# Guard, write indices and start-up fillers in a fused attention, expert and feed-forward kernel

## The chip, the core and the metric

One core of a Trainium2 chip runs the whole program. The metric is the device time of one execution in microseconds; three executions of the kernel before took 903.16, 903.29 and 904.66 us, median 903.29. The profile is of a further execution.

## What is computed

q, k, v, a_re and a_im have the shape (4, 8, 768, 48): batch, heads, positions, head size. Each (batch, head) carries a complex state S:

```
mag = sqrt(a_re^2 + a_im^2);  a = (a_re, a_im) * min(mag, 0.999) / (mag + 1e-6)
S[t] = a[t] * S[t-1] + k[t] v[t]^T        (complex; k, v real)
y[t] = q[t] . Re S[t]
x    = y as (3072, 384)
tokens with x . w_skip > 0: e = argmax(x @ w_gate), x += p_e * relu(x @ w1[e]) @ w2[e]   (8 experts, 384 x 1024)
h = x @ w_in;  out = (h * tanh(softplus(h))) @ w_out                                     (384 x 2048 x 384)
```

## The kernel before

The program is a sequence of blocks. In each, the five queues (PE is TensorE, ACT is ScalarE, DVE is VectorE, POOL is GpSimd, SP is SyncE) run lists of instructions written out by hand, with semaphores between them. At the end of a block every engine issues a DRAIN, which lasts until its work is over, and a barrier of all engines follows. The order in each list is the order of issue. There is no planner.

**Attention** (function `attention`) works on 24 chunks of 128 positions, six for each batch. A closed form with logarithms, exponentials and angles takes the place of the recurrence inside a chunk. It holds for values of a in a range; DVE notes the lowest a_re and the highest log magnitude of each unit of chunks in the tile `seen` (`lowest`, `highest`). PE's `step(n)` makes the scores, transposes the next chunk's rotated q and k (`turn`), and sums y; `back(n)` transposes y back, ACT's `result(n)` copies it to `x_sb`, and SP stores six chunks at a time to `x_all`. PE closes the block with fillers (`keep_busy`, products whose result nobody reads). A product of this kind in 32-bit floats leaves two records in the trace, so five calls make ten.

**Step by step** (function `step_by_step`) holds the recurrence written as a loop of 768 steps, for inputs outside of the range. Its block first works out the guard on DVE: a minimum and a maximum over `seen`, two comparisons into `out_of`, a product on PE that sums over the 128 partitions (L910), and two more operations that write the integer `bad`. PE, ACT, SP and DVE wait for it, load it into a register (`value_load`, L898: a TENSOR_LOAD, a conversion and an assertion), and skip the loop with a branch where it is 0, as with these inputs.

**Routing** transposes x_sb, makes the logits, and sorts the tokens into pairs of tiles of 112 rows, each pair of one expert. It writes two tables of row numbers: for reading, and for writing back.

**Experts** runs a loop over the pairs, 8 here, one for each expert. PE: the first layer, the transposes of the next pair's rows (`turn`, L1586), the second layer. ACT and DVE split the hidden values, and between the pairs the next expert's weights, into a high and a low part (`w_hi`, `w_lo`), since products are made of three of reduced precision. POOL fetches and stores rows with indirect DMAs:

```
with pool.Fori(0, n) as t:
    pool.wait_ge(x_turned, t + 2)      # PE has transposed the pair before
    pool.wait_ge(kept, t + 2)          # DVE has copied it
    gather(t + 2)                      # id_read copy (L1471), two gathers (L1475)
    pool.tensor_copy(id_write[:], ...) # L1489
    pool.wait_ge(idw_ok, t + 1)
    for h in range(2): wait for y_ok, then scatter (L1495)
    pool.wait_ge(stored, t * 32 + 32)
```

When the last scatter has landed, SP loads the first rows for the feed-forward. PE fills the time with 28 calls (L1617).

**Feed-forward** works on 8 groups of three chunks. PE makes nine transposes (`turn`, L1799) for the first group, ACT copies them to x_hi and DVE makes x_lo, and then `first(i, j)` makes two 128-wide slices of the hidden layer, nine products each; ACT and DVE work out h * tanh(softplus(h)) in passes (L1702, L1706, L1710; L1753, L1755, L1761), split it (L1717, L1769), and `second(i, j)` sums the output two steps behind. `first(i, j + 2)` waits for L1761 of step j.

Of the kernel before, what the change touches and what calls it, by code (L numbers as in the profile page):

```python
# [14 lines left out]
P = 128  # L15
# [27 lines left out]

def attention(nc, ctx, qk, v, a_re, a_im, x_sb, x_all, x_saved, seen, ident, ones, causal):

    def sb(name, shape, dt=F32):
        return ctx.enter_context(nc.sbuf_tensor(name, shape, dt))
# [22 lines left out]
    g_mid = sb("g_mid", [UC, DM])  # L70
    g_both = sb("g_both", [UC, H, 2, D])
    tri_th = sb("tri_th", [P, P])
    full_th = sb("full_th", [P, P])
# [26 lines left out]
    score = sem("score"); masked = sem("masked"); y_sum = sem("y_sum"); y_ok = sem("y_ok")  # L100
    yT_ok = sem("yT_ok"); y_tr = sem("y_tr"); kv_sum = sem("kv_sum"); kv_read = sem("kv_read"); state_ok = sem("state_ok")
    CK = NC - 1

    def heads_of(ap):
# [36 lines left out]
    with nc.Block() as block:  # L141
# [83 lines left out]
        def _(sp):  # L225
# [54 lines left out]
            for n in range(NT):  # L280
                k, w = phase(n)
                if k == 2 and w < NU:
                    decay_rows(w)
                    if w + 3 < NU:
                        load_decay(w + 3)
                if n + 4 < NT:
                    load_qk(n + 4)
                if n + 2 < NT:
                    load_v(n + 2)
                if k == 0 and w < NU:  # L290
                    logr_rows(w)
                if n % NC == NC - 1:
                    sp.wait_ge(y_ok, n + 1)
                    sp.dma_start(tokens(x_all)[:, n - NC + 1:n + 1], x_sb[:, n - NC + 1:n + 1]).then_inc(x_saved, 16)

        @block.scalar
        def _(act):
# [131 lines left out]
            for n in range(NT):  # L429
# [68 lines left out]
                else:  # L498
# [9 lines left out]
                    columns(n)  # L508
            result(NT - 1)

        @block.vector
        def _(dve):
# [83 lines left out]
            def advance(n):  # L596
                if n % NC < CK:
                    add_kv(n)
                    carry_on(n)

            def rotate_q(n):
                if n < NT:
                    decay_qk(n)
                    turn_q(n)
# [19 lines left out]
            for n in range(NT):  # L624
# [29 lines left out]
                elif k == 0:  # L654
                    mask(n)
                    if w < NU:
                        log_mag(w)
                        wrap(s + 1)
                    advance(n)
                    rotate_q(n + 2)  # L660
                    if w < NU:
                        wrap(s + 2)
                        log_ratio(w)
                elif k == 1:
                    mask(n)
                    if w + 1 < NU:
                        tangent(w + 1)
                    advance(n)
                    if n == 3:
                        wrap(s + 2)  # L670
                    rotate_q(n + 2)
                    if w < NU:
                        highest(w)
                else:
                    mask(n)
                    advance(n)
                    rotate_q(n + 2)
                    if w + 1 < NU:
                        lowest(w + 1)
                        wrap(START[w + 1])  # L680

        @block.tensor
        def _(pe):
# [161 lines left out]
            for n in range(NT):  # L845
                step(n)
            back(NT - 1)
            keep_busy(5)

# [17 lines left out]

def step_by_step(nc, ctx, qk, v, a_re, a_im, x_sb, x_all, x_saved, seen, y_steps, ones):

# [7 lines left out]
    BH = B * H  # L877
    ext = sb("ext", [P, 2])
    out_of = sb("out_of", [P, 2])
    bad = sb("bad", [1, 1], I32)  # L880
    g = {n: sb(f"step_{n}", [D, BH, 1]) for n in ("q", "k", "ar", "ai")}
# [8 lines left out]
    ps = ctx.enter_context(nc.psum_tensor("ps_step", [P, 8, 512], F32))  # L890
    viol = sem("viol"); summed = sem("viol_sum"); bad_ok = sem("bad_ok"); chain = sem("chain_s"); loops = sem("loops")
    loaded = sem("step_in"); sq = sem("step_sq"); root = sem("step_root"); prod = sem("step_prod")
# [3 lines left out]

    def outside(eng):
        return eng.value_load(bad[0:1, 0:1], min_val=0, max_val=1)  # L898

    with nc.Block() as block:  # L900
        @block.tensor
        def _(pe):
            def keep_busy(times):

                for _ in range(times):
                    pe.matmul(ps[:, 5, 0:P], ones[:], ones[:], start=True, stop=True)

            keep_busy(4)
            pe.wait_ge(viol, 1)
            pe.matmul(ps[:, 4, 0:2], ones[:], out_of[:], start=True, stop=True).then_inc(summed, 1)  # L910
            keep_busy(6)
            pe.wait_ge(bad_ok, 1)
            with pe.If(outside(pe) > 0):
                pe.sem_inc(y_sum)
# [11 lines left out]
        def _(act):  # L926
            act.wait_ge(bad_ok, 1)
            with act.If(outside(act) > 0):
                with act.Fori(0, S) as n:
# [4 lines left out]
        def _(sp):  # L934
            sp.wait_ge(bad_ok, 1)
            with sp.If(outside(sp) > 0):
                sp.sem_inc(yrow_free)
# [32 lines left out]
        def _(dve):  # L970
# [7 lines left out]

            dve.tensor_reduce(ext[:, 0:1], seen[:, 0], AX.X, ALU.min)
            link(dve.tensor_reduce(ext[:, 1:2], seen[:, 1], AX.X, ALU.max))  # L980
            link(dve.tensor_scalar(out_of[:, 0:1], ext[:, 0:1], RE_LOW, None, ALU.is_lt))
            dve.tensor_scalar(out_of[:, 1:2], ext[:, 1:2], MAG_LOG_HIGH, None, ALU.is_gt).then_inc(viol, 1)
            dve.wait_ge(summed, 1)
            link(dve.tensor_reduce(ext[0:1, 0:1], ps[0:1, 4, 0:2], AX.X, ALU.add))
            dve.tensor_scalar(bad[:], ext[0:1, 0:1], 0.0, None, ALU.is_gt).then_inc(bad_ok, 1)
            dve.wait_ge(bad_ok, 1)

            STEPS = 15
# [36 lines left out]

            with dve.If(outside(dve) > 0):

# [387 lines left out]
def experts(nc, ctx, loads, x_all, tile_ids, tile_gates, first_i, ident):  # L1415
# [35 lines left out]
    with nc.Block() as block:  # L1451
# [16 lines left out]
        def _(pool):  # L1468
# [13 lines left out]
            with pool.Fori(0, n) as t:  # L1482

                pool.wait_ge(x_turned, t + 2)
                pool.sem_inc(ticks["pool"])
                pool.wait_ge(kept, t + 2)
                pool.sem_inc(ticks["pool"])
                gather(t + 2)
                pool.tensor_copy(id_write[:], tile_ids[1][0:TILE, bass.ds(t * 2, 2)]).then_inc(idw_ok, 1)  # L1489
                pool.wait_ge(idw_ok, t + 1)  # L1490
# [129 lines left out]
def feed_forward(nc, ctx, loads, x_all, out, ident):  # L1620
# [42 lines left out]
    with nc.Block() as block:  # L1663
# [121 lines left out]
        def _(pe):  # L1785
# [45 lines left out]
            for tt in range(GT):  # L1831
                turn(0, tt)
            for i in range(NG):
                for j in range(NP):
# [11 lines left out]
def program(nc, a_re, a_im, qk, v, w_route, w1, w2, w_in, w_out, out):  # L1846
    with ExitStack() as ctx:
# [9 lines left out]
        x_saved = ctx.enter_context(nc.semaphore("x_saved"))  # L1857
        seen = sb("seen", [P, 2, NU])
        y_steps = nc.dram_tensor("y_steps", (P, NT, DM), F32).ap()
        with ExitStack() as c:  # L1860
            cx = ExitStack()
            x_sb = cx.enter_context(nc.sbuf_tensor("x_sb", [P, NT, DM], F32, side="right"))
            with ExitStack() as c2:
                attention(nc, c2, qk, v, a_re, a_im, x_sb, x_all, x_saved, seen, ident, ones, causal)
            with ExitStack() as c2:
                step_by_step(nc, c2, qk, v, a_re, a_im, x_sb, x_all, x_saved, seen, y_steps, ones)
            loads = Weights(nc, c, w1, w2, w_in, w_out)
# [40 lines left out]
```

## Time and profile before

| | us |
|---|---|
| median of three executions | 903.29 |
| the profiled execution | 901.91 |
| its span, first to last instruction | 900.19 |
| PE busy | 849.0 (94%) |
| DVE busy | 580.2 (64%) |
| ACT busy | 524.3 (58%) |
| POOL busy | 159.7 (18%) |
| mean granted clock of PE | 0.987 |

The span is cut by the blocks: attention to about 274, step by step to 278, routing to 319.6, experts to 471.7, feed-forward to the end. All times are from the span's start. The granted clock is the share of full speed, 2.4 GHz, that PE was given; it is 1.00 or 0.50. "Idle before" in a row is the time for which the engine had nothing running ahead of it, and what ended it. Register, load, branch and DRAIN instructions don't count as busy, and stand in the view of a source line with the letter q behind the engine's name.

### The profile page before, as it was taken

The numbers are of one execution on the slowest core, as the hardware profiler recorded it, in microseconds if no ns is written. First come the engines' busy times: TensorE is split into PE (matmuls) and PEld (weight loads), VectorE is DVE, ScalarE is ACT, GpSimd is POOL, SyncE is SP. The second block draws the span as 40 slices with busy tenths as digits, with TensorE's granted clock in tenths as the row PEclk, the third lists the DMA queues.
The fourth block names the chain that finished last, engine by engine and source line by source line (L and its number), as shares of the span: only waits on it lengthen the run. The fifth ranks groups of instructions, "written<-read, shape, count | busy, mean of one in ns | idle before, by whom it ended". The sixth has DMA issues, their size and how long they took to land. (4 is left out here: it accounts for less than half of the span.)

```text
span 900.2 us, 15312 instructions
## 1 busy us (share of the span) xinstructions
PE 849.0 (94%) x5927; PEld 790.6 (88%) x5927; DVE 580.2 (64%) x836; ACT 524.3 (58%) x807; POOL 159.7 (18%) x165
## 2 busy tenths in 40 slices
PE   6779999999998979999998999999999999999998
PEld 4567778777886869999998999999999999999998
DVE  5786988888653867688634665555555555656553
ACT  7676878977543225555514556566555655555554
POOL 2542354334420033332320000000000000000000
PEclk9999999999999989999998999999999999999999
DMA  4432343312306055766531120000001000000000
GB/s 158 141 111 59 128 129 117 122 54 72 115 19 229 1 189 189 273 248 235 205 91 44 54 62 27 27 27 27 27 1 40 15 27 27 27 27 1 27 1 27
DMA packets 27239, 76.50 MB, mean 85 GB/s; under 512 B 3624, under 2 KB 16800, under 8 KB 25120
## 3 DMA queue, kind: packets, MB, share of 16 engines
q1 hardware_dynamic: 24864, 69.33, 22.7%
q0 software_dynamic: 2304, 6.20, 2.2%
q8 instruction: 48, 0.79, 0.4%
q14 instruction: 23, 0.19, 0.1%
HBM read 63.22 MB, written 12.19 MB: 84 GB/s over the span
## 5 line engine op out<-in xcount | busy, mean ns | idle before, releaser
L1761 DVE SCALAR_TENSOR_TENSOR tb<-tb,ps_ffn 128x384 f32<-128x384 f32 x128 | 65.2, 551 | 112.0 <-ACT tb L1710 112.0
L1789 PE MATMUL ps_ffn<-x_hi,w_ffn_hi 128*128 128x384 f32 x384 | 132.1, 344 | 5.4 <-DVE tb L1761 3.0
L1789 PE MATMUL ps_ffn<-w_ffn_hi,g_hi 128*128 128x384 f32 x384 | 132.1, 344 | 0.8 <-DVE g_lo L1769 0.8
L1791 PE MATMUL ps_ffn<-x_hi,w_ffn_lo 128*128 128x384 f32 x384 | 130.8, 341 | 0.0
L1790 PE MATMUL ps_ffn<-x_lo,w_ffn_hi 128*128 128x384 f32 x384 | 130.6, 340 | 0.0
L1791 PE MATMUL ps_ffn<-w_ffn_hi,g_lo 128*128 128x384 f32 x384 | 129.6, 338 | 0.0
L1790 PE MATMUL ps_ffn<-w_ffn_lo,g_hi 128*128 128x384 f32 x384 | 129.6, 337 | 0.0
L1706 ACT ACTIVATE tb<-tb 128x768 f32<-128x768 f32 x64 | 54.1, 846 | 90.8 <-DVE tb L1755 90.8
L1769 DVE TENSOR_TENSOR g_lo<-tb,g_hi 128x768 fp32r<-128x768 f32 x64 | 61.4, 959 | 58.4 <-ACT g_hi L1717 58.4
L1717 ACT ACTIVATE g_hi<-tb 128x768 fp32r<-128x768 f32 x64 | 54.2, 847 | 69.4 <-DVE tb L1761 69.4
L1789 PEld LDWEIGHTS ps_ffn<-x_hi,w_ffn_hi 128*128 128x128 f32 x384 | 73.0, 190 | 8.5 <-DVE tb L1761 5.4
L1098 DVE TENSOR_TENSOR w_lo<-w_raw,w_hi 128x768 fp32r<-128x768 f32 x64 | 57.0, 954 | 26.4 <-ACT w_hi L1091 26.4
L1789 PEld LDWEIGHTS ps_ffn<-w_ffn_hi,g_hi 128*128 128x128 f32 x384 | 72.1, 188 | 1.8 <-DVE g_lo L1769 1.1
L1790 PEld LDWEIGHTS ps_ffn<-x_lo,w_ffn_hi 128*128 128x128 f32 x384 | 73.1, 190 | 0.0
L1791 PEld LDWEIGHTS ps_ffn<-x_hi,w_ffn_lo 128*128 128x128 f32 x384 | 72.9, 190 | 0.0
L1790 PEld LDWEIGHTS ps_ffn<-w_ffn_lo,g_hi 128*128 128x128 f32 x384 | 72.2, 188 | 0.0
L1791 PEld LDWEIGHTS ps_ffn<-w_ffn_hi,g_lo 128*128 128x128 f32 x384 | 72.1, 188 | 0.0
L373 ACT ACTIVATE qkT<-ps_att 96x512 f32<-96x512 f32 x96 | 50.9, 591 | 31.1 <-PE ps_att L730 31.1
L1091 ACT ACTIVATE w_hi<-w_raw 128x768 fp32r<-128x768 f32 x64 | 48.6, 834 | 33.7 <-PE ps_moe L1580 33.7
L1702 ACT ACTIVATE tb<-ps_ffn 128x384 f32<-128x384 f32 x128 | 57.2, 479 | 11.1 <-PE ps_ffn L1791 11.0
L1755 DVE SCALAR_TENSOR_TENSOR tb<-tb 128x768 f32<-128x768 f32 x64 | 61.3, 958 | 2.2
L1578 PE MATMUL ps_moe<-xe_hi,w_hi 128*128 128x224 f32 x192 | 54.0, 281 | 2.1 <-DVE xe_lo L1531 2.1
(225 smaller groups left out, 1848.0 us busy)
## 6 DMA issues: line engine op xcount, KB each, us to landing
w_raw<-w_in SPq DMA_DIRECT2D x16, 1536.0 KB, 6.5
qk<-qk_in SPq DMA_DIRECT2D x24, 384.0 KB, 3.3
v<-v_in SPq DMA_DIRECT2D x24, 192.0 KB, 3.4
x_all<-x_sb SPq DMA_DIRECT2D x4, 1152.0 KB, 4.6
xg<-x_all SPq DMA_DIRECT2D x24, 192.0 KB, 2.7
out<-ob SPq DMA_DIRECT2D x24, 192.0 KB, 1.9
re<-a_re_in SPq DMA_DIRECT2D x7, 576.0 KB, 4.0
im<-a_im_in SPq DMA_DIRECT2D x7, 576.0 KB, 5.0
```

What stands on the lines that cost most here:

```text
L373: act.activation(qkT[n % 2][:, u % 2, 4 * (u // 2):4 * (u // 2) + 4, :], psT[(n * 4 + u) % 3][0:2 * D].rearrange("p (h t) -> p h t", h=4), ...
L1098: dve.tensor_tensor(quarter(lo, i), quarter(raw, i), quarter(hi, i).bitcast(F32), ALU.subtract).then_inc(done, 1)
L1578: pe.matmul(out_ap, l_hi, r_hi, start=start, stop=False)
L1702: act.activation(tb[j % TB][:, f], psH[j % 2][:, f], ACT.Exp).then_inc(e_ok, 1)
L1706: act.activation(tb[j % TB][:], tb[j % TB][:], ACT.Ln, bias=1.0, scale=0.5).then_inc(ln_ok, 1)
L1717: act.activation(g_hi[j % GB][:], tb[j % TB][:], ACT.Copy).then_inc(hi_ok, 1)
L1755: dve.scalar_tensor_tensor(t[:], t[:], 2.0, t[:], ALU.add, ALU.mult).then_inc(n_ok, 1)
L1761: dve.scalar_tensor_tensor(t[:, f], t[:, f], 1.0, psH[j % 2][:, f], ALU.subtract, ALU.mult)\
L1769: dve.tensor_tensor(g_lo[j % GB][:], tb[j % TB][:], g_hi[j % GB][:].bitcast(F32), ALU.subtract)\
L1789: pe.matmul(out_ap, l_hi, r_hi, start=start, stop=False)
L1790: pe.matmul(out_ap, l_hi, r_lo, start=False, stop=False)
L1791: return pe.matmul(out_ap, l_lo, r_hi, start=False, stop=stop)
```

## The change

The guard moves into the attention block: DVE's first four operations behind chunk 21 (`limits`), the product behind PE's step 22, the last two behind chunk 23 (`verdict`). Each of SP, ACT, DVE and PE loads `bad` in that block, PE ahead of its closing fillers, which are eight calls now for five. The second block has the branches alone, and no fillers. POOL copies id_write at the head of its loop. The feed-forward's PE makes nine filler calls behind its first transposes.

```diff
@@ attention
+    CHECK = NT - 3
+    def load_outside(eng, name):
+        eng.wait_ge(bad_ok, 1)
+        outside[name] = eng.value_load(bad[0:1, 0:1], min_val=0, max_val=1)
@@ sync: for n in range(NT)
+                if n == NT - 1:
+                    load_outside(sp, "sp")
                 if n % NC == NC - 1:
                     sp.wait_ge(y_ok, n + 1)
@@ scalar
             result(NT - 1)
+            load_outside(act, "act")
@@ vector
+            def limits():
+                dve.wait_ge(low_ok, NU)
+                dve.wait_ge(high_ok, NU)
+                dve.tensor_reduce(ext[:, 0:1], seen[:, 0], AX.X, ALU.min).then_inc(ext_ok, 1)
+                dve.tensor_reduce(ext[:, 1:2], seen[:, 1], AX.X, ALU.max).then_inc(ext_ok, 1)
+                dve.wait_ge(ext_ok, 2)
+                dve.tensor_scalar(out_of[:, 0:1], ext[:, 0:1], RE_LOW, None, ALU.is_lt)
+                dve.tensor_scalar(out_of[:, 1:2], ext[:, 1:2], MAG_LOG_HIGH, None, ALU.is_gt).then_inc(viol, 1)
+            def verdict():
+                dve.wait_ge(summed, 1)
+                dve.tensor_reduce(ext[0:1, 0:1], psP[0:1, 0:2], AX.X, ALU.add).then_inc(ext_ok, 1)
+                dve.wait_ge(ext_ok, 3)
+                dve.tensor_scalar(bad[:], ext[0:1, 0:1], 0.0, None, ALU.is_gt).then_inc(bad_ok, 1)
...
+                if n == CHECK:
+                    limits()
+                if n == NT - 1:
+                    verdict()
+            load_outside(dve, "dve")
@@ tensor
             for n in range(NT):
                 step(n)
+                if n == CHECK + 1:
+                    pe.wait_ge(e_ok, NT)
+                    pe.wait_ge(th_frac, NT)
+                    pe.wait_ge(viol, 1)
+                    pe.matmul(psP[:, 0:2], ones[:], out_of[:], start=True, stop=True).then_inc(summed, 1)
             back(NT - 1)
-            keep_busy(5)
+            load_outside(pe, "pe")
+            keep_busy(8)
@@ step_by_step, tensor (act, sp and dve alike; dve also loses the six operations)
-            keep_busy(4)
-            pe.wait_ge(viol, 1)
-            pe.matmul(ps[:, 4, 0:2], ones[:], out_of[:], start=True, stop=True).then_inc(summed, 1)
-            keep_busy(6)
-            pe.wait_ge(bad_ok, 1)
-            with pe.If(outside(pe) > 0):
+            with pe.If(outside["pe"] > 0):
@@ experts, gpsimd
             with pool.Fori(0, n) as t:
+                pool.tensor_copy(id_write[:], tile_ids[1][0:TILE, bass.ds(t * 2, 2)]).then_inc(idw_ok, 1)
                 pool.wait_ge(x_turned, t + 2)
...
                 gather(t + 2)
-                pool.tensor_copy(id_write[:], tile_ids[1][0:TILE, bass.ds(t * 2, 2)]).then_inc(idw_ok, 1)
                 pool.wait_ge(idw_ok, t + 1)
@@ feed_forward, tensor
             for tt in range(GT):
                 turn(0, tt)
+            for _ in range(9):
+                pe.matmul(psH[1][:, 0, 0:P], ident[:], ident[:], start=True, stop=True)
```

The tiles `seen`, `ext` and `out_of` are allocated in the attention's scope now, and `bad` in the program's.

## Rows read from the trace of the kernel before

**Rows 1.** The page: busy time, share of the span, instructions

```profile
PE 849.0 (94%) x5927; PEld 790.6 (88%) x5927; DVE 580.2 (64%) x836; ACT 524.3 (58%) x807; POOL 159.7 (18%) x165
```

**Rows 2.** Timeline, PE then DVE, from attention's end: start, length, instruction, idle before

```profile
271.96 0.60 PE L737 MATMUL ps_att<-ident,yT 112*128 112x112 f32 x4 [0.69 <-ACT yT L381]
272.40 1.29 PE L825 MATMUL ps_att<-causal,ident 128*128 128x128 f32 x10
...
274.95 0.28 PE L910 MATMUL ps_step<-out_of,ones 128*128 128x2 f32 x2
275.10 1.58 PE L906 MATMUL ps_step<-ones 128*128 128x128 f32 x12
278.07 1.50 PE L1241 MATMUL ps_route<-ident,x_sb 128*128 128x128 f32 x12 [1.39 <-PEq L900]
...
273.98 0.16 DVE L979 TENSOR_REDUCE ext<-seen 128x1 f32<-128x9 f32 x1 [5.11 <-PEq L141]
```

**Rows 3.** Source line L141, attention's closing barrier: nanoseconds least/median/most, first and last start

```profile
L141 PEldq DRAIN  x1: 1693/1693/1693, 272.0 to 272.0; - x1
```

**Rows 4.** Source line L898, the loads of `bad`

```profile
L898 PEldq TENSOR_LOAD <-bad x1: 1127/1127/1127, 275.6 to 275.6; - x1
```

**Rows 5.** Source lines L1026 and L900, DVE's branch and its DRAIN

```profile
L1026 DVEq COMPARE_BRANCH  x1: 73/73/73, 277.1 to 277.1; - x1
...
L900 DVEq DRAIN  x1: 64/64/64, 277.7 to 277.7; - x1
```

**Rows 6.** Timeline, PE and ACT, at the start of the feed-forward

```profile
463.81 6.41 PE L1617 MATMUL ps_moe<-ident 128*128 128x128 f32 x56
...
471.79 1.18 PE L1799 MATMUL ps_ffn<-ident,xg 128*128 128x128 f32 x9 [1.57 <-PEq L1451]
...
475.11 0.69 PE L1789 MATMUL ps_ffn<-x_hi,w_ffn_hi 128*128 128x384 f32 x1 [2.15 <-DVE x_lo L1747]
...
485.74 0.44 PE L1789 MATMUL ps_ffn<-x_hi,w_ffn_hi 128*128 128x384 f32 x1 [1.31 <-DVE tb L1761]
...
481.27 0.49 ACT L1702 ACTIVATE tb<-ps_ffn 128x384 f32<-128x384 f32 x1 [2.39 <-PE ps_ffn L1791]
```

**Rows 7.** Stretches: length, busy by engine, then the granted clock, DMA share, GB/s

```profile
238.84:242.25 3.41, 2.03 (x29) 1.79 (x30) 1.37 (x2) 1.19 (x2) 3.41 (x4) 1.00 0.00 0
242.25:245.67 3.42, 3.42 (x19) 3.42 (x19) 1.38 (x2) 0.00 (x1) 0.72 (x1) 0.50 0.46 121
474.36:481.19 6.83, 6.08 (x19) 6.09 (x20) 0.69 (x2) 0.49 (x1) 0.00 (x0) 0.50 0.22 72
481.19:484.40 3.21, 3.21 (x19) 2.92 (x17) 1.52 (x2) 1.48 (x3) 0.00 (x0) 1.00 0.00 0
```

**Rows 8.** Timeline, DVE, the mask of chunk 22

```profile
259.75 1.52 DVE L569 TENSOR_TENSOR att<-ps_att,causal 128x512 f32<-128x512 f32 x2 [1.15 <-PE ps_att L753]
```

**Rows 9.** Source line L1449, PE's register loads in the experts' block

```profile
L1449 PEldq TENSOR_LOAD <-first_i x16: 294/302/314, 319.9 to 444.6; - x16
```

**Rows 10.** Experts: POOL's timeline and groups, landing time, PE and DVE beside it

```profile
339.02 3.25 POOL L1471 COPY id_read<-tile_ids 112x2 int32 x1 [8.47 <-DVE xn L1535]
...
358.90 0.40 POOL L1471 COPY id_read<-tile_ids 112x2 int32 x1 [4.39 <-DMA x_all<-yk,id_write]
...
361.40 0.94 POOL L1475 DMA_INDIRECT xg<-x_all,id_read  x1 [0.31 <-issue]
...
465.45 0.95 POOL L1495 DMA_INDIRECT x_all<-yk,id_write  x1 [0.67 <-issue]
...
L1489 POOL COPY id_write<-tile_ids 112x2 int32 x8 | 1.5, 191 | 0.0
...
xg<-x_all,id_read POOLq DMA_INDIRECT x2, 5.6
...
369.89 0.74 PE L1586 MATMUL ps_moe<-ident,xg 112*128 112x112 f32 x6
...
363.03 3.56 DVE L1098 TENSOR_TENSOR w_lo<-w_raw,w_hi 128x768 fp32r<-128x768 f32 x4 [3.77 <-ACT w_hi L1091]
```

More of the change, by code:

```diff
@@ L41, in tokens, with attention @@
     return rows[0:B * S].rearrange("(t p) n -> p t n", p=P)
-def attention(nc, ctx, qk, v, a_re, a_im, x_sb, x_all, x_saved, seen, ident, ones, causal):
+def attention(nc, ctx, qk, v, a_re, a_im, x_sb, x_all, x_saved, bad, ident, ones, causal):
     def sb(name, shape, dt=F32):
@@ L71, in attention @@
     g_both = sb("g_both", [UC, H, 2, D])
+    seen = sb("seen", [P, 2, NU])
+    ext = sb("ext", [P, 2])
+    out_of = sb("out_of", [P, 2])
     tri_th = sb("tri_th", [P, P])
@@ L101, in attention @@
     yT_ok = sem("yT_ok"); y_tr = sem("y_tr"); kv_sum = sem("kv_sum"); kv_read = sem("kv_read"); state_ok = sem("state_ok")
+    ext_ok = sem("ext_ok"); viol = sem("viol"); summed = sem("viol_sum"); bad_ok = sem("bad_ok")
     CK = NC - 1
+    CHECK = NT - 3
+    outside = {}
+    def load_outside(eng, name):
+        eng.wait_ge(bad_ok, 1)
+        outside[name] = eng.value_load(bad[0:1, 0:1], min_val=0, max_val=1)
     def heads_of(ap):
@@ L846, in _ @@
                 step(n)
+                if n == CHECK + 1:
[3 more added lines that the diff above has]
+                    pe.matmul(psP[:, 0:2], ones[:], out_of[:], start=True, stop=True).then_inc(summed, 1)
             back(NT - 1)
-            keep_busy(5)
+            load_outside(pe, "pe")
+            keep_busy(8)
+    return outside
 E_N, F1 = 8, 1024
@@ L865, with step_by_step @@
 CLAMP = 1e9
-def step_by_step(nc, ctx, qk, v, a_re, a_im, x_sb, x_all, x_saved, seen, y_steps, ones):
+def step_by_step(nc, ctx, qk, v, a_re, a_im, x_sb, x_all, x_saved, outside, y_steps, ones):
     def sb(name, shape, dt=F32):
@@ L877, in step_by_step @@
     BH = B * H
-    ext = sb("ext", [P, 2])
-    out_of = sb("out_of", [P, 2])
-    bad = sb("bad", [1, 1], I32)
     g = {n: sb(f"step_{n}", [D, BH, 1]) for n in ("q", "k", "ar", "ai")}
@@ L890, in step_by_step @@
     ps = ctx.enter_context(nc.psum_tensor("ps_step", [P, 8, 512], F32))
-    viol = sem("viol"); summed = sem("viol_sum"); bad_ok = sem("bad_ok"); chain = sem("chain_s"); loops = sem("loops")
+    chain = sem("chain_s"); loops = sem("loops")
     loaded = sem("step_in"); sq = sem("step_sq"); root = sem("step_root"); prod = sem("step_prod")
@@ L895, in step_by_step @@
     YB = BH * D // 512
-    def outside(eng):
-        return eng.value_load(bad[0:1, 0:1], min_val=0, max_val=1)
     with nc.Block() as block:
@@ L902, in _ @@
         def _(pe):
-            def keep_busy(times):
-                for _ in range(times):
-                    pe.matmul(ps[:, 5, 0:P], ones[:], ones[:], start=True, stop=True)
-            keep_busy(4)
-            pe.wait_ge(viol, 1)
-            pe.matmul(ps[:, 4, 0:2], ones[:], out_of[:], start=True, stop=True).then_inc(summed, 1)
-            keep_busy(6)
-            pe.wait_ge(bad_ok, 1)
-            with pe.If(outside(pe) > 0):
+            with pe.If(outside["pe"] > 0):
                 pe.sem_inc(y_sum)
@@ L926, in _ @@
         def _(act):
-            act.wait_ge(bad_ok, 1)
-            with act.If(outside(act) > 0):
+            with act.If(outside["act"] > 0):
                 with act.Fori(0, S) as n:
@@ L934, in _ @@
         def _(sp):
-            sp.wait_ge(bad_ok, 1)
-            with sp.If(outside(sp) > 0):
+            with sp.If(outside["sp"] > 0):
                 sp.sem_inc(yrow_free)
@@ L977, in link @@
                 dve.wait_ge(chain, done[0])
[L979 to L986, printed above, removed]
             STEPS = 15
@@ L1024, in step @@
                 dve.tensor_copy(yrow[:].rearrange("o (j n) -> o j n", j=YB), ps[0:1, 0:YB]).then_inc(y_row, 1)
-            with dve.If(outside(dve) > 0):
+            with dve.If(outside["dve"] > 0):
                 dve.sem_inc(prod)
@@ L1857, in program @@
         x_saved = ctx.enter_context(nc.semaphore("x_saved"))
-        seen = sb("seen", [P, 2, NU])
+        bad = sb("bad", [1, 1], I32)
         y_steps = nc.dram_tensor("y_steps", (P, NT, DM), F32).ap()
@@ L1863, in program @@
             with ExitStack() as c2:
-                attention(nc, c2, qk, v, a_re, a_im, x_sb, x_all, x_saved, seen, ident, ones, causal)
+                outside = attention(nc, c2, qk, v, a_re, a_im, x_sb, x_all, x_saved, bad, ident, ones, causal)
             with ExitStack() as c2:
-                step_by_step(nc, c2, qk, v, a_re, a_im, x_sb, x_all, x_saved, seen, y_steps, ones)
+                step_by_step(nc, c2, qk, v, a_re, a_im, x_sb, x_all, x_saved, outside, y_steps, ones)
             loads = Weights(nc, c, w1, w2, w_in, w_out)
```

## The prediction

> **What bounds the kernel now.** The page first [rows 1]: TensorE (PE) works in 94% of the span, so time is won where PE stands still or its clock is low. The change touches three places; at each I read the timeline, then the sequencers' own instructions, then the clock by stretch.
>
> At the end of attention PE's last real work, the transposes of L737, starts at 271.96; routing's first transpose starts at 278.07 [rows 2]. What lies between belongs to no result: fillers, the guard's small VectorE (DVE) operations from 273.98 on, its product at 274.95, and sequencer work. Attention's closing barrier opens when the last engine's DRAIN is over. PE's runs from 272.0 for 1.69 us, so to 273.7 [rows 3]; the next block's first instruction is at 273.98, so a barrier costs 0.28. From 275.6 the engines load `bad` (1.13 us on PE) [rows 4], then convert, assert and branch. DVE's branch is at 277.1, its DRAIN only at 277.7 [rows 5], and routing begins 0.97 us after that branch.
>
> In the experts PE is the bound, and GpSimd (POOL) must fetch and store rows in time. At the feed-forward's start PE stands idle for 1.57 us, makes nine transposes (471.79, 1.18 us), and stands idle again until 475.11 for x_lo [rows 6], which hangs on a table load and six small operations of ACT and DVE. The granted clock is 0.50 from 474.36 to 481.19 (1.2 GHz) and 1.00 (2.4 GHz) after that [rows 7]: the first products all run at the low rate.
>
> **Part 1: the guard.** From the end of PE's DRAIN to routing is 273.7 to 278.07, 4.37 us. The barrier (0.28) and the stretch from DVE's branch on (0.97) stay, 1.25 together. So 3.12 us go: six DVE operations, both filler groups, the wait for `bad` and its load.
>
> Added: (a) four DVE operations behind chunk 21. The product at 274.95 had waited for the same four since 273.98 [rows 2], so they take at most 0.97 us; DVE idles 1.15 before the mask at 259.75, the one that follows them [rows 8]. Hidden; up to 0.97 if that idle time were gone. (b) The guard's product in step 22, two PE records. It stands at 274.95 and the next filler at 275.10 [rows 2], where fillers are 0.11 apart: 0.14 us with what it displaces. PE runs without a gap there, so all of it counts (bounds 0 and 0.4). (c) The verdict behind mask(23), and DVE's and SP's loads. PE's last transposes need that mask, so `bad` is on its way before 271.96. Behind SP's new wait only the last store is queued, which must wait for a copy made after those transposes. Nothing, with up to 0.3 if SP were still loading. (d) ACT's load stands behind its last copy, which begins when the transposes are over, 272.6: done by 274.1 even at 1.13 + 0.4 us.
>
> (e) So PE decides. Its load stands between the last transposes and the fillers, so the fillers wait for it. Such a load took PE 0.30 us in the experts' block [rows 9] and 1.13 here, where four engines load at once and the last store of x_sb is under way. In its new place PE has neither, so I take 0.30; convert and assert add about 0.4 (1.13 us from 275.6 leaves that much to a branch at 277.1). The fillers begin at 272.7. Eight calls make sixteen records (five made ten [rows 2]). Fifty-six took 6.41 us [rows 6], so they are (6.41 - 0.27)/55 = 0.112 us apart: over at 272.7 + 15 x 0.112 + 0.3 = 274.7. The DRAIN ends 1.0 us later than it did. Part 1: 3.12 - 1.0 - 0.14 = **2.0 us**. With 1.13 us for the load it is 1.2; if the load cost PE nothing, 2.7.
>
> A rule weighs against this part. The first row is DVE's own: its branch takes 0.07 us, yet its DRAIN starts 0.6 us after it [rows 5], so something stalls behind a taken branch. The Trainium skill ("Runtime: NRT & Kernel Launch", section "Instruction fetch mechanics") says that a taken branch to a place outside the two pages held forces a fetch before execution goes on. By that rule the stall stays in the new block too, as my 0.97 us has it; the trace agrees that there is one. Should the 3 us of work ahead of the branch have hidden a part of it, that is rival 2.
>
> **Part 2: write indices ahead of the gather.** The copy of L1489 (0.19 us) leaves its place behind the gathers and follows the wait for the last stores, ahead of the waits for x_turned and kept and of the id_read copy. It issues no DMA. In the tile of 358.90, id_read took 0.40 us and in that of 339.02 3.25 us [rows 10]: DVE's w_lo operations hold such a copy until they are over. id_write now takes that wait, to 359.3, and id_read follows at about 359.6 and the gathers 0.4 us later than now. Their second half is issued at 361.40 and lands 5.6 us later (median), 367.0; PE wants it at 369.89 [rows 10]. Slack 2.9, of which 0.4 is used, in each tile behind the first. With no slack seven tiles would lose 2.8 us.
>
> A gain could only be at the tail, where the first scatter need not wait for the copy. But the last scatter, 465.45, starts 0.67 us behind the end of the first [rows 10], and in between POOL waits for DVE's second yk, which no copy moves; the feed-forward's loads wait for that scatter. Part 2: **0** (bounds 0.3 gained, if the first scatter's rows leave the queue earlier, and 0.3 lost).
>
> **Part 3: nine calls behind the first transposes.** Eighteen records, 18 x 0.112 = 2.0 us behind 472.97: over at about 475.0, when x_lo comes; the products start at 475.11 or 0.1 later. Of two idle stretches, 1.57 and 2.15 us, only the first stays. At 278.07 an idle stretch of 1.39 us between full-width work ended without a fall [rows 2, 7]. I take the clock as held.
>
> Its worth: 19 products ran in 6.08 us at 0.50, 0.32 apart; at 1.00, 19 in 3.21, 0.17 to 0.18 apart [rows 7]. ACT's second exponential waits for 18 of them and began at 481.27, 6.16 us behind 475.11. At full clock: 17 x 0.177 + 0.34 + 0.1 = 3.45, so 2.7 us earlier. That is the path: ACT and DVE go on from it to L1761, for which PE idles 1.31 us ahead of 485.74 [rows 6], and everything behind moves with it. The size hangs on how long the clock is low: 6.83 us here, 3.42 at 242.25 [rows 7], where it would be 3.42 x (1 - 0.177/0.32) = 1.5. Over several executions I take **2.2** (bounds 0 and 2.8).
>
> **Sum.** 2.0 + 0 + 2.2 = 4.2 us. The profiled execution took 901.91 (its span and 1.7 around it): 897.7. The median shown, 903.29, lies 1.4 above it, and I carry that over: **899.1 us**.
>
> **Rivals.**
> 1. *The clock falls all the same.* For: at 242.25 it fell after a stretch in which PE was idle for about the same 1.4 us [rows 7]. Against: that work was on few rows and columns, and 278.07. Only part 1 is left: 901.3.
> 2. *The sequencers pay at the branch what they save at the load*, by rows 5: the stall grows by what ran ahead of it, and PE's load takes 1.13. Against: the branch led to the same place before. Part 1 comes to nothing: 903.3 - 2.2 = 901.1.
> 3. *Both*: 903.3, no change. (That the guard is not worked out earlier can't be: its inputs are complete before chunk 21.)
> 4. *The lock makes it slower.* If id_read, now second, came behind DVE's next w_lo group, 363.03 to 366.59 [rows 10], the second gather would be issued at 366.6 + 2.1 = 368.7 and land at 374.3, 4.4 us after PE wants it, in six tiles: 26 us, about 925. It decides from an id_read later than 363.0; I have 359.6.
>
> **Chances.** Forecast 0.66 (own range 897.9 to 900.7), rival 1 0.14, rival 2 0.10, rival 3 0.08, rival 4 0.02. A measurement tells 0.2%, 1.8 us, from no change. Faster by more (below 901.5) are the forecast and most of rivals 1 and 2: 0.85. Within: 0.13. Slower: 0.02. The range runs from 897.2 (2.7 + 0.3 + 2.8 = 5.8 off the median, rounded up) to 901.8, which takes in rivals 1 and 2 and leaves out 3 and 4.
>
> **What would show it.** Part 1: DVE's six operations before 270, PE's load near 0.3 us, its fillers over near 274.8, routing's first transpose near 276.1. Wrong, if from the barrier to routing takes over 1.5 us. Part 2: id_write ahead of id_read, each gather 0.3 to 0.5 us later against its tile, no wait of PE for xg behind tile 0, the last scatter unmoved. Part 3: clock 1.00 through the start, ACT's second exponential 3.5 us behind the first product. Wrong, if the clock is 0.50 there, or the fillers end behind x_lo.

## The result and the profile after

| | before | after |
|---|---|---|
| median of the comparison, us | 904.21 | 896.50 |
| lowest and highest | 899.56 to 906.44 | 893.38 to 898.96 |
| profiled span | 900.19 | 894.5 |

The ratio is 0.9914, with a 95% interval of 0.9894 to 0.9934: 7.8 us faster (6.0 to 9.6). The forecast was a gain of 4.2 us to 899.1, with a range of 897.2 to 901.8. The measured 896.5 lies below that range, and the most that the bounds of its terms add up to (5.8 us; the range's lower end is 6.1 below 903.3) is less than the smallest gain in the interval. One execution of the kernel before took 1053.73 us; it counts in the median of 904.21 and is left out of the ratio and of the highest time. Single executions of either kernel differ by up to 7 us. Much of that lies in attention, where the low stretches of the clock fall differently each time: in the traces of this study its last transposes start anywhere from 270.7 to 276.7 us. So the parts below are read from starts inside the traces, and the totals only bound them.

The page of the kernel after, busy time (answers [rows 1]):

```profile
PE 845.0 (94%) x5931; PEld 787.5 (88%) x5931; DVE 580.9 (65%) x836; ACT 523.7 (59%) x807; POOL 159.6 (18%) x165
```

TensorE (PE) has four records more and 4.0 us less to do. Only 0.7 us of that lies in the feed-forward's start, where the held clock makes the products short but eighteen filler records are added. From ACT's second exponential there to the end, where nothing was edited, PE's busy time went from 412.1 to 409.3 us. That is the first sign of a term that the sum did not have.

Timeline of the kernel after, PE, at step 22 (start, length, instruction):

```profile
267.44 0.39 PE L837 MATMUL ps_att<-qkT,state 96*48 96x128 f32 x4
267.76 0.38 PE L885 MATMUL ps_att<-out_of,ones 128*128 128x2 f32 x2
268.00 2.03 PE L787 MATMUL ps_att<-qkT 96*128 96x128 f32 x16
```

The guard's product stands 0.32 us behind the group before it, and the scores (L787) 0.24 behind the product. In the kernel before, the scores of that step (L753) stood 0.32 behind the same group, so the product costs 0.24 us.

The same view, PE at attention's end, and DVE's last two guard operations (answers [rows 2]):

```profile
270.68 0.14 DVE L626 TENSOR_REDUCE ext<-ps_att 1x1 f32<-1x2 f32 x1
270.85 0.14 DVE L628 TENSOR_SCALAR bad<-ext 1x1 int32<-1x1 f32 x1
...
273.95 0.60 PE L771 MATMUL ps_att<-ident,yT 112*128 112x112 f32 x4 [0.69 <-ACT yT L394]
274.82 2.05 PE L859 MATMUL ps_att<-causal,ident 128*128 128x128 f32 x16 [0.27 <-issue]
278.07 1.50 PE L1256 MATMUL ps_route<-ident,x_sb 128*128 128x128 f32 x12 [1.20 <-PEq L936]
```

From the last transposes to routing's first is 278.07 - 273.95 = 4.12 us, where it was 6.11. `bad` is written 3 us before the last transposes.

Source lines of the kernel after: the loads of `bad`, the drains at attention's closing barrier, DVE's branch and its next DRAIN (answers [rows 3 to 5]; nanoseconds least, median, most, then starts):

```profile
L113 SPq TENSOR_LOAD <-bad x1: 493/493/493, 271.0 to 271.0; - x1
L113 DVEq TENSOR_LOAD <-bad x1: 552/552/552, 271.0 to 271.0; - x1
L113 PEldq TENSOR_LOAD <-bad x1: 495/495/495, 274.0 to 274.0; - x1
L113 ACTq TENSOR_LOAD <-bad x1: 475/475/475, 274.6 to 274.6; - x1
...
L152 PEldq DRAIN  x1: 1993/1993/1993, 274.9 to 274.9; - x1
L152 ACTq DRAIN  x1: 8/8/8, 275.4 to 275.4; - x1
...
L1041 DVEq COMPARE_BRANCH  x1: 73/73/73, 277.1 to 277.1; - x1
...
L936 DVEq DRAIN  x1: 55/55/55, 277.7 to 277.7; - x1
```

PE's DRAIN ends at 276.9, about 1.5 us after ACT's began: the eight fillers set the barrier now. The 0.6 us between DVE's branch and its DRAIN is still there. PE's load took 0.50 us where one in the experts takes 0.30 [rows 9].

Timeline at the start of the feed-forward, and two windows of it (length, busy by engine, clock, DMA share, GB/s; answer [rows 6, 7]):

```profile
470.96 1.23 PE L1814 MATMUL ps_ffn<-ident,xg 128*128 128x128 f32 x9 [1.57 <-PEq L1466]
472.02 2.17 PE L1849 MATMUL ps_ffn<-ident 128*128 128x128 f32 x18
474.28 0.45 PE L1804 MATMUL ps_ffn<-x_hi,w_ffn_hi 128*128 128x384 f32 x1
...
477.71 0.49 ACT L1717 ACTIVATE tb<-ps_ffn 128x384 f32<-128x384 f32 x1 [1.07 <-PE ps_ffn L1806]
...
471.00:475.00 4.00, 3.92 (x31) 3.66 (x32) 1.49 (x3) 2.46 (x4) 0.00 (x0) 1.00 0.41 126
475.00:481.00 6.00, 5.79 (x34) 5.47 (x32) 1.52 (x2) 2.13 (x4) 0.00 (x0) 1.00 0.05 16
```

The second idle stretch is full, the clock is 1.00 throughout, and ACT's second exponential comes 3.43 us behind the first product instead of 6.16.

Timeline of POOL in a middle tile (answers [rows 10]):

```profile
357.96 0.50 POOL L1499 COPY id_write<-tile_ids 112x2 int32 x1 [4.28 <-DMA x_all<-yk,id_write]
358.40 0.17 POOL L1486 COPY id_read<-tile_ids 112x2 int32 x1
359.41 0.96 POOL L1490 DMA_INDIRECT xg<-x_all,id_read  x1 [0.83 <-POOL id_read L1486]
```

The first copy took 0.50 us, where id_read had taken 0.40 in that place, and the second began while it ran.

**The span cut at eight starts.** The table gives, for both kernels and all experiments, the distances between: A, PE's last transposes of attention; R, routing's table load on ACT; T0, T1, T7, the first, second and eighth `turn` of the experts; F, the feed-forward's table load; X, its second exponential on ACT; and the last instruction. Each is the difference of two starts in one trace, in us; X to end goes to the start of the last instruction, those of the sequencers counted.

| kernel | A to R | R to T0 | T0 to T1 | T1 to T7 | T7 to F | F to X | X to end |
|---|---|---|---|---|---|---|---|
| before | 6.07 | 41.81 | 16.00 | 102.03 | 33.88 | 9.52 | 418.87 |
| after | 4.08 | 41.80 | 15.16 | 102.01 | 33.92 | 6.79 | 416.73 |
| e1_before_again | 6.07 | 41.78 | 16.03 | 102.01 | 33.93 | 9.52 | 418.92 |
| e2_after_again | 4.08 | 42.07 | 15.16 | 102.01 | 33.90 | 6.79 | 416.70 |
| e3_guard_only | 4.08 | 41.82 | 15.03 | 102.01 | 33.91 | 8.30 | 416.76 |
| e4_fillers_only | 6.06 | 41.76 | 16.14 | 102.03 | 33.91 | 6.83 | 418.93 |
| e5_after_old_addresses | 4.08 | 41.76 | 14.91 | 102.03 | 33.90 | 6.83 | 418.91 |
| e6_before_up_64 | 6.07 | 41.75 | 15.71 | 102.01 | 33.89 | 8.22 | 417.04 |
| e7_after_up_32 | 4.08 | 41.93 | 15.05 | 101.99 | 33.91 | 6.84 | 419.36 |
| e8_write_indices_only | 6.07 | 41.77 | 15.81 | 102.03 | 33.93 | 9.38 | 418.94 |
| e9_seven_calls_more | 5.64 | 41.75 | 15.75 | 102.01 | 33.90 | 6.79 | 416.68 |
| e10_calls_ahead_of_load | 2.86 | 41.70 | 15.07 | 102.01 | 33.92 | 6.79 | 416.73 |
| e11_calls_behind_first_turn | 4.08 | 41.71 | 16.10 | 103.93 | 33.94 | 6.78 | 416.71 |
| e12_both | 2.86 | 41.82 | 15.91 | 104.54 | 33.91 | 6.79 | 416.69 |

Four columns differ between before and after: 1.99, 0.84, 2.73 and 2.14 us, together 7.7. Two of them, T0 to T1 and X to end, were in no term of the prediction.

### The profile page after: what moved, and what is told of

The parts are those of the page before. It is cut to its first block and busy times, and to the rows that moved or that the text cites. A ratio compares the mean times of both kernels' runs of the same rounds, so it can differ in the third digit from the quotient of the medians.

```text
span 894.5 us, 15322 instructions
## 1 busy us (share of the span) xinstructions
PE 845.0 (94%) x5931; PEld 787.5 (88%) x5931; DVE 580.9 (65%) x836; ACT 523.7 (59%) x807; POOL 159.6 (18%) x165
## 3 DMA queue, kind: packets, MB, share of 16 engines
q0 software_dynamic: 2304, 6.20, 2.2%
## 5 line engine op out<-in xcount | busy, mean ns | idle before, releaser
L1804 PE MATMUL ps_ffn<-x_hi,w_ffn_hi 128*128 128x384 f32 x384 | 130.0, 339 | 3.8 <-DVE tb L1776 3.7
L1806 PE MATMUL ps_ffn<-x_hi,w_ffn_lo 128*128 128x384 f32 x384 | 129.0, 336 | 0.0
```

Source lines behind the costliest of these rows:

```text
L1804: pe.matmul(out_ap, l_hi, r_hi, start=start, stop=False)
L1806: return pe.matmul(out_ap, l_lo, r_hi, start=False, stop=stop)
```

## The experiments

### Both kernels once more

Edit: none.

> The kernel before once more, beside the others of this call. It separates two theories on the 2.1 us that the changed kernel gained inside the feed-forward, behind its first exponentials, where nothing was edited (its 384-column products follow each other by 0.1747 us on average there, those of before by 0.1760). Theory A (the program: its tiles lie 64 bytes lower): here again 0.1760, and from the second exponential to the end 418.9 us. Theory B (the chip, or the execution): here what the changed kernel shows in this call, 0.1747 and 416.8 us. Ratio 1.000 by both, and its interval shows what a comparison of equal kernels can tell.

> The changed kernel once more, beside the one of before on the same chip. Theory A: pitch 0.1747 us, ratio 0.991 to 0.993. Theory B: the pitch of this call's e1, and a ratio of 0.994 to 0.995 (2.0 us of the guard and 2.7 of the clock, 4.7 of 903, and what luck in the clock adds). A third theory, C: the clock's low stretches cost the kernel before more on average than the one profile shows; then the pitches agree and the ratio is still near 0.992.

Measured: 0.9989 (0.9972 to 1.0006) and 0.9936 (0.9911 to 0.9961), the latter 5.8 us (3.5 to 8.0). The columns repeat to 0.05 us except R to T0 of the second (0.27). X to end is again 418.9 for the one and 416.7 for the other on the same chip: theory A, and what the columns show belongs to the kernels. A total is good to about 2 us.

### One part of the change at a time

e3_guard_only leaves the copy of id_write behind the gather and takes the nine feed-forward calls out:

```diff
             with pool.Fori(0, n) as t:
-                pool.tensor_copy(id_write[:], ...)
...
                 gather(t + 2)
+                pool.tensor_copy(id_write[:], ...)
...
-            for _ in range(9):
-                pe.matmul(psH[1][:, 0, 0:P], ident[:], ident[:], start=True, stop=True)
```

> The guard's part alone (write indices and feed-forward as before). From the start of PE's last transposes of attention to routing's first: 4.1 us for 6.1. At the start of the feed-forward the clock falls to 0.50 and ACT's second exponential starts some 6.2 us behind PE's first product. Forecast's step: 2.0 us, ratio 0.9978. Theory A adds 2.1 (the tiles lie as in the changed kernel): 0.9955, pitch 0.1747.

e4_fillers_only is the kernel before with those nine calls added:

```diff
             for tt in range(GT):
                 turn(0, tt)
+            for _ in range(9):
+                pe.matmul(psH[1][:, 0, 0:P], ident[:], ident[:], start=True, stop=True)
```

> The nine filler calls of the feed-forward alone, all else as before. The clock stays at 1.00, the second exponential starts 3.5 us behind the first product; attention to routing 6.1 us. Forecast's step: 2.2 us (2.7 where the low stretch would have been 6.8 us), ratio 0.9970 to 0.9976. By A the pitch is 0.1760 (tiles as before). By C the gain is over 3 us: 0.9965 or less.

e8_write_indices_only is the kernel before with the copy moved:

```diff
             with pool.Fori(0, n) as t:
+                pool.tensor_copy(id_write[:], ...)
...
                 gather(t + 2)
-                pool.tensor_copy(id_write[:], ...)
```

> The write indices' part alone, all else as before. Forecast's step: nothing, ratio 1.000 (bounds 0.3 us either way): id_write waits for DVE's w_lo in id_read's place, gathers about 0.1 to 0.4 us later in their tile, no wait of PE for xg behind tile 0; from the routing's table load to the feed-forward's 193.7 us as before. A rival for the 0.8 us that the changed kernel gained in that stretch: this part did it, then 192.9 here; by A1 it was the addresses, then 193.7 here.

Measured: 0.9951 (0.9929 to 0.9972), 0.9988 (0.9970 to 1.0007) and 0.9989 (0.9961 to 1.0017). By the columns the calls give 2.7 us in F to X and nothing elsewhere; the copy gives nothing (102.03, 33.93); the guard part gives 1.99 in A to R, and with it come both unforeseen gains, 0.97 in T0 to T1 and 2.1 in X to end, though nothing of the guard runs there. In e3 F to X is 8.30 instead of 9.52 without any calls: its low stretch there was 3.4 us long, not 6.8. So the calls are worth 2.7 us or 1.5, as the clock falls. The totals of e4 and e8 can't be told from 1.000: here the columns decide, not the totals.

### Where the tiles lie

The change gives up the 72-byte tile `seen` in the outer scope and puts the 4-byte `bad` there, so every tile allocated after it on that side lies 64 bytes lower; the feed-forward's weights, allocated from the other side, don't move. Each of the next three kernels adds one unused tile and changes nothing else: e5 is after with 64 bytes behind `bad`, e6 is before with 64 bytes behind `seen`, e7 is after with 32 bytes behind `bad`:

```diff
+        spare = sb("spare", [P, 16])   # e5 and e6; [P, 8] in e7
```

> The changed kernel with one unused tile of 64 bytes in each partition behind bad, so that x_hi, g_hi and all tiles behind it lie where the kernel before has them (x_hi0 at 32608, in the changed kernel at 32544). Theory A1 (the addresses make the products faster): pitch back at 0.1760 us, second exponential to end 418.9 for 416.7, time 2.2 us above the changed kernel's. Theory A2 (something else that the guard's part changed, such as where the code lies): 0.1747 and 416.7 as in the changed kernel.

> The kernel before with the unused tile of 64 bytes behind seen, so that its tiles lie 64 bytes higher (x_hi0 at 32672), nothing else changed. If what counts is the place within 128 bytes (96 before, 32 in the changed kernel, here 32 again), the second exponential to the end takes 416.7 us for 418.9, and the kernel is 2.2 to 3.0 us (0.9967 to 0.9976) faster with no other edit. If only lower is faster, or by A2, 418.9 and ratio 1.000.

> The changed kernel with 32 bytes more, so x_hi0 at 32576, at 64 within 128. It tells whether the place within 64 bytes counts as well. If the gain comes from lying 64 bytes apart from the feed-forward's weights (both at 96 before), this is between the two: 416.7 to 418.9. If a start at a multiple of 64 is best, below 416.7.

Source lines of the feed-forward's third product of the second layer (nanoseconds least, median, most; first and last start in us), in before, after, e5, e6 and e7:

```profile
L1791 PE MATMUL ps_ffn<-w_ffn_hi,g_lo x384: 332/337/343, 489.7 to 897.1; 128*128 128x384 f32 x192
```

```profile
L1806 PE MATMUL ps_ffn<-w_ffn_hi,g_lo x384: 332/338/339, 486.1 to 891.3; 128*128 128x384 f32 x192
```

```profile
L1806 PE MATMUL ps_ffn<-w_ffn_hi,g_lo x384: 332/337/343, 482.6 to 890.0; 128*128 128x384 f32 x192
```

```profile
L1791 PE MATMUL ps_ffn<-w_ffn_hi,g_lo x384: 332/336/339, 489.6 to 895.2; 128*128 128x384 f32 x192
```

```profile
L1806 PE MATMUL ps_ffn<-w_ffn_hi,g_lo x384: 335/338/342, 486.3 to 894.1; 128*128 128x384 f32 x192
```

From the first to the last is 407.4, 405.2, 407.4, 405.6 and 407.8 us. A median duration of one product does not show it; the distance over a long stretch of equal work does. By the starts of neighbouring 384-column products (distances over 250 ns left out) the mean pitch, the time from one product to the next, is 175.97, 174.72, 175.97, 174.79 and 176.23 ns. The tile x_hi lies at 96, 32, 96, 32 and 64 bytes past a multiple of 128. So the gain follows the address and not the code: the new kernel at old addresses loses it, the old kernel moved up by 64 bytes has most of it (X to end 417.04), and a third position is slightly worse than the old.

Taken by layer, the pitch shows that this is not one effect of the place within 128 bytes:

| kernel | x_hi at | first layer, ns | second layer, ns |
|---|---|---|---|
| before | 32608 | 175.9 | 176.0 |
| after | 32544 | 173.4 | 175.5 |
| e5_after_old_addresses | 32608 | 175.9 | 176.0 |
| e6_before_up_64 | 32672 | 176.0 | 173.3 |
| e7_after_up_32 | 32576 | 176.5 | 175.8 |

In after and in e6 every feed-forward tile that moved lies at the same place within 128 bytes, and yet the products of the first layer are the faster ones in after, and those of the second layer in e6. All seven traces with the addresses of after have 173.4 to 173.5 in the first layer; e6 is a single trace. So the address decides, but its remainder by 128 alone does not say which products gain.

The totals, 0.9944 (0.9916 to 0.9972), 0.9985 (0.9958 to 1.0011) and 0.9946 (0.9919 to 0.9973), are too wide to tell 2 us. The first and second layers together have 2304 such products, so 1.25 ns each would make 2.9 us, where 2.1 to 2.2 are measured. Product by product, after against before, distances between two products of one layer are 3.0 us shorter in sum, those from one layer to the other 0.1 longer, and those over 240 ns, mostly waits of PE, 0.8 longer: faster products wait somewhat longer for the other engines. All tiles on that side move together, so which of them matters, and by what mechanism, stays open; a place at a multiple of 128 was not tried.

### An instruction fetch beside a gather

In the stretch T0 to T1, POOL issues the two halves of a gather at the same moments in both kernels, 8.4 and 9.8 us behind T0, but PE's `turn` had to wait 2.51 us for it before and 1.02 after. Timelines of PE, before and after:

```profile
335.84 0.79 PE L1586 MATMUL ps_moe<-ident,xg 112*128 112x112 f32 x6 [2.51 <-DMA xg<-x_all,id_read]
```

```profile
334.99 0.79 PE L1601 MATMUL ps_moe<-ident,xg 112*128 112x112 f32 x6 [1.02 <-DMA xg<-x_all,id_read]
```

The DMA queues in the window 328.2 to 334.6, while the gather is under way (packets, MB, share of 16 engines), before and after:

```profile
q1 hardware_dynamic: 272, 1.78, 68.0%
q0 software_dynamic: 122, 0.33, 16.0%
q8 instruction: 1, 0.02, 0.9%
```

```profile
q1 hardware_dynamic: 272, 1.77, 66.8%
q0 software_dynamic: 128, 0.34, 18.4%
q14 instruction: 1, 0.01, 0.5%
```

The gather has 128 packets (q0). All of them start within the window in after, and six come later in before, where a q8 packet falls among them. q8 carries 48 packets and 0.79 MB in the whole span. The Trainium skill ("Runtime: NRT & Kernel Launch", section "Instruction fetch mechanics") says that a sequencer refills in blocks of 16 KiB, 256 instructions, by its own DMA, mostly hidden. The trace agrees on the size: 0.79 MB in 48 packets are 16 KiB each. If it is this packet that holds the gather back, one of them was not hidden here.

e9_seven_calls_more gives PE in the guard part of the new kernel the number of filler calls of the old (15):

```diff
             load_outside(pe, "pe")
-            keep_busy(8)
+            keep_busy(15)
```

> The kernel after, with 15 instead of 8 filler calls behind TensorE's guard load: TensorE's code ahead of the experts is then as long as before the change. Theory A (the 0.85 us of the second gather come from an instruction fetch of TensorE that falls into it): the fetch's packet moves from 16.4 us to about 13.4 us behind the experts' first turn, and the stretch from the first turn to the second goes from 15.16 us back to about 16.0 us. Theory B (the earlier address load on the engines, or the order of the queues, makes the gather early): the stretch stays at 15.0 to 15.2 us wherever the fetch lies. By either the seven calls (7 x 0.26 us) make the gap between attention and routing longer by up to 1.8 us, so the median should be 1.5 to 2.8 us over the kernel after by A, 0.5 to 1.9 us by B; the segment decides, not the total.

Measured: 0.9945 (0.9923 to 0.9968); A to R +1.56, T0 to T1 15.75. Its DMA queues in the same window of that stretch (330.6 to 337.0), and its wait:

```profile
q0 software_dynamic: 126, 0.34, 18.0%
q8 instruction: 1, 0.02, 1.0%
```

```profile
337.93 0.79 PE L1601 MATMUL ps_moe<-ident,xg 112*128 112x112 f32 x6 [2.16 <-DMA xg<-x_all,id_read]
```

By the starts of the packets, q8's came 13.1 us behind T0 again (before: 13.1; after: 16.4), so q8 moves with PE's code, and 0.6 us of the 0.84 were lost. Theory A holds, for 0.6 rather than 0.85; the 0.25 left over is no more than the traces within one of the two groups below differ by. Over all traces of the table the order is clean: a q8 packet between 11.5 and 13.5 us behind T0 goes with a stretch of 15.7 to 16.1, one at 16.0 or later with 14.9 to 15.2. That the packet itself holds the gather back is read from this coincidence; no run moved the packet without also moving PE's code.

### Can more be had in the same way?

e10_calls_ahead_of_load moves the fillers of attention's end:

```diff
             back(NT - 1)
+            keep_busy(4)
             load_outside(pe, "pe")
-            keep_busy(8)
```

> The kernel after, with four filler calls ahead of TensorE's guard load and none behind it. Theory A (the drain at the attention's end, 1.99 us in the trace of after, waits for the eight calls behind the load): the drain begins when four calls (1.0 us from 274.82) are through, the routing's table load comes about 1.0 us earlier, gap 4.08 to about 3.0 us. Theory B (another engine's load or drain sets the barrier): gap 3.9 to 4.1 us, nothing gained. TensorE's code is eight instructions shorter, so the fetch should stay behind the second gather and that stretch at 15.0 to 15.2 us. Total by A 1 us under the kernel after, by B the same.

e11_calls_behind_first_turn covers the first idle stretch of the experts, whose products run at the low clock:

```diff
             turn(0)
+            for _ in range(9):
+                pe.matmul(psH[1][:, 0, 0:P], ident[:], ident[:], start=True, stop=True)
```

> The kernel after, with nine filler calls (18 matmuls) behind the experts' first turn, where TensorE idles 2.1 us before its first product and the granted clock is low for 6.8 us from 320.8 us. Theory A (as at the feed-forward's start, the idle stretch brings the clock down and the calls hold it): no low stretch there, first product without idle before it, stretch from first to second turn 15.16 to about 13 us, less what the fetch of TensorE's now 18 instructions later code takes back (up to 0.85 us): 13.0 to 13.9 us, total 1.3 to 2.2 us under the kernel after. Theory B (the second gather or the down projection's weights bound this stretch, not the products): TensorE waits the gained time for xg or weights instead, stretch 14.8 to 15.2 us, total unchanged.

e12_both has the two edits.

> Both together: the four calls ahead of the guard load with none behind, and the nine calls behind the experts' first turn. Theory A (the two are in different stages and add up): gap about 3.0 us and stretch from first to second turn 13.0 to 13.9 us, total 2.3 to 3.2 us under the kernel after. Theory B (each is swallowed by a wait behind it): total within 0.5 us of the kernel after.

Measured: 0.9908 (0.9881 to 0.9934), 0.9965 (0.9942 to 0.9988) and 0.9944 (0.9914 to 0.9975). The timeline of e10:

```profile
276.68 0.60 PE L771 MATMUL ps_att<-ident,yT 112*128 112x112 f32 x4 [0.69 <-ACT yT L394]
277.12 1.07 PE L859 MATMUL ps_att<-causal,ident 128*128 128x128 f32 x8
279.54 1.28 ACT L1237 ACT_TABLE_LOAD   x1 [1.73 <-PEq L936]
```

The four calls run while PE's sequencer loads `bad`, the other four are gone, and the routing comes 1.22 us earlier than in after: theory A, and 0.2 more than it said. PE's DRAIN now ends at 278.2 and SP's at 278.4, so PE is no longer the last. This is the best kernel of the study by its columns; its total, 0.9908, can't be told from 0.9914 and 0.9936 of after.

e11 is slower than after by its columns (2.9 us, T0 to T7); the totals overlap. Its PE and its clock:

```profile
316.45 0.77 PE L1601 MATMUL ps_moe<-ident,xg 112*128 112x112 f32 x6 [1.88 <-PEq L1197]
317.05 2.19 PE L1607 MATMUL ps_moe<-ident 128*128 128x128 f32 x18
319.32 0.37 PE L1593 MATMUL ps_moe<-xe_hi,w_hi 128*128 128x224 f32 x1
...
332.55 1.38 PE L1601 MATMUL ps_moe<-ident,xg 112*128 112x112 f32 x6 [4.93 <-DMA xg<-x_all,id_read]
...
320.00:329.90 9.90, 7.62 (x69) 7.43 (x67) 7.89 (x13) 2.18 (x4) 6.11 (x4) 1.00 0.73 281
329.90:336.70 6.80, 4.15 (x16) 4.00 (x17) 1.97 (x3) 2.73 (x4) 0.39 (x1) 0.50 0.09 24
```

The calls did hold the clock, and the first products ran at 1.00. But here the second gather sets the next turn, as theory B had it. PE now waits 4.93 us for it. In that idle stretch the clock falls, and the products behind it pay: T1 to T7 is 1.9 us longer, which neither theory expected. T0 to T1 is 16.10, not the 14.8 to 15.2 of theory B. The calls also lengthened PE's code, and the q8 packet, 11.5 us behind T0, falls between the gather's issue and its landing again, though ahead of its first packet (12.7). e12_both has the 1.22 us at attention's end and a loss in the experts too (T1 to T7 2.5 us longer). In it the clock fell all the same at 316.8, while the calls ran, for 3.4 us, and once more in the wait for the gather; so the calls did not hold the clock in each trace.

## Why the prediction was wrong, and where it was right

**What failed** is the step "The change touches three places", from which the sum takes its three terms: all else was put at nothing without a reason. Two effects lie outside of the three places.

1. *Term left out, 2.1 us, shown.* The prediction counted instructions, waits and queues of each moved step, but not that moving `seen` and `bad` shifts the addresses of all tiles behind them, although the description of the change names the move. In the feed-forward's long run the products follow each other 1.25 ns closer on average, most of it in the first layer. [Rows 1] had 94% of the span at PE, so 0.5% of the 417 us behind X is worth as much as either idle stretch that I worked out.
2. *Term left out, 0.84 us; shown that it goes with PE's code length, argued that the fetch is the cause.* Seven filler calls fewer moved an instruction fetch of PE out of the second gather. The prediction had that very wait in reach: it followed POOL's copies to the gathers, but took the landing time as a constant 5.6 us [rows 10]. It worked out the slack of 2.9 us for the tiles behind the first; the wait of 2.51 us at T1 stands in none of its rows.

**Part 1, the guard: forecast 2.0, measured 1.75** (1.99 in A to R, less 0.24 for the product). The steps one by one: (a) the four DVE operations ran in the idle time before the mask; they cost nothing. (b) The product cost 0.24 us, not 0.14: the records around it are farther apart than fillers are among themselves. The bound of 0.4 held it. (c) `bad` was ready 3 us early. (d) ACT's drain began 1.4 us before PE's ended. (e) PE's load took 0.50 instead of 0.30, and the fillers ended 2.92 us behind the last transposes instead of 2.74. From DRAIN's end to routing it is 1.18 us, forecast 1.25. Rival 2 is out: the 0.6 us behind the branch neither grew nor shrank.

**Part 2, the write indices: forecast 0, measured 0** within 0.05 us in each column behind T1. The gathers were to be 0.3 to 0.5 us later; from the third turn on they are issued 0.11 to 0.14 later behind the turn before them, in after and in e8 alike, so that step was mis-sized by a factor of about three; the slack made it cost nothing either way. In the tile shown the two copies end 0.61 us after the wait, where e3 has one copy of 0.58. The wait for DVE's w_lo operations, the lock of rival 4, is paid once, by whichever copy comes first, and the second adds next to nothing. Rival 4 needed an id_read later than 363.0 in that tile, and had 358.4. The last scatter, forecast unmoved, goes at 464.62 with 1.45 us of waiting for DVE's yk: a faster way to the first scatter is lost in that wait.

**Part 3, the calls: forecast 2.2** as a mean of 1.5 and 2.7; measured 2.73 against a low stretch of 6.8 us, and 1.4 to 1.5 against one of 3.4 (e3 and e6, without calls, against 6.8 with them). In the five traces without the calls (before, e1, e3, e6, e8) the low stretch is 6.8 us three times and 3.4 twice, and F to X is 2.2 us longer on average than with them, so the mean of 2.2 held. Rival 1 is out: none of the nine traces with the calls has a low stretch there. One support for that is not where the prediction cites it: [rows 7] have no stretch at 278.07, but the trace of before does show a clock of 1.00 from 276.38 to 279.79.

**The account.** 1.75 + 0.84 + 2.14 and 2.2 to 2.7 make 6.9 to 7.5 us. The two measurements, 7.8 (6.0 to 9.6) and 5.8 (3.5 to 8.0), hold that. The second would hold the forecast's 4.2 as well, so it is the columns that show the terms left out. Without those two it is 4.0 to 4.5, where the forecast was.

## What to carry to other kernels

Ask of each change also what it moves without naming it: the addresses of all tiles allocated later, and, as the runs suggest, the place in time of each engine's instruction fetches. Where one engine is busy for 90% of the span, a shift of 0.5% in its pitch is worth as much as an idle stretch closed. Before an idle stretch is filled to hold the clock, find what ends the stretch behind it: in the feed-forward it was the products, and the calls gave 1.5 to 2.7 us; in the experts it was a gather, and with them the loop took 2.9 us longer. To compare such edits, cut the span at a few fixed starts: most of these distances repeat to 0.05 us where totals scatter by several.

## What the runs showed of the hardware

- Products of 384 columns followed each other at 173.4 ns in the first layer and 175.5 in the second with x_hi at 32544, at 175.9 and 176.0 at 32608, at 176.5 and 175.8 at 32576, and at 176.0 and 173.3 at 32672. The address alone made the difference; why is open.
- An instruction packet of 16 KiB on q8, which moves with PE's code, goes with an indirect gather that is complete 0.6 to 0.9 us later when it falls between the gather's issue and its landing. That it is the cause is argued.
- One word loaded from `bad` into a register took 0.48 to 0.55 us on four engines here, 1.13 on PE before [rows 4], and 0.30 in the experts [rows 9]; why is open.
- After a held start, the clock fell to 0.50 for 6.8 us in an idle wait of 4.93 us (e11_calls_behind_first_turn), so the clock that the calls had held was lost again in the next wait.
